# Attention and mixture-of-experts kernel: k prepared ahead of q, launch constants cleared by VectorE, launch results spread over more PSUM banks

## The chip, the cores and the metric

The kernel runs on one core of one Trainium2 chip. The metric is the device time of one execution in microseconds (us), as the median of several runs. The core has five engines that this text names: TensorE (PE in the profile, with its weight loads as PEld), VectorE (DVE), ScalarE (ACT), GpSimd (POOL) and SyncE (SP), which here only issues transfers.

## The reference

Three stages, of which the change touches the first:

```
q_bits = (einsum(q, proj) > 0); k_bits = (einsum(k, proj) > 0)     # 6 bits per row
mask   = q_bucket[:, :, :, None] == k_bucket[:, :, None, :]
scores = where(mask, q @ k.T / sqrt(64), -1e9)
attn   = softmax(scores) @ v                    # 2 x 8 heads, 768 rows of 64
x      = two of eight experts for each of 1536 rows of 512 (relu between 1024 wide)
out    = (h - tanh(h)) @ w_out, h = x @ w_in    # 512 -> 2048 -> 512
```

## The kernel before

There are 16 heads and each is worked in 6 steps, 96 in all. Every engine has its own hand-written order, and semaphores hold the engines together. A step `g` of the main loop belongs to 128 rows of q of one head; `r` is the step's number within a pass of two heads (0 to 11). The first pass is written out, passes 1 to 3 are a loop, and passes 4 to 7 are written out again (`over_heads`, L285).

A head has to be prepared before its scores. The preparation has six steps too, `s = 6h + p`: each takes 256 rows of q or k. PE turns them (`first_turn` L1117 at launch, `turn` L1129 later), ACT copies the turned values out of PSUM to one of two buffers `raw` (`raw_copy` L686), POOL rounds them to a high part (`split` L539, the copy of L481) and takes the low part as a difference (L550; at launch DVE does that, `first_lo` L857). PE multiplies both parts by `proj` (`bit_values` L1148, the matmuls of L1157 and L1158), and DVE makes bits of the result (`bits` L865). For k POOL has more to do: `set_k_rows` (L552) copies the high part of k into the other operand and then puts the bits, times a penalty, beside it. With that the mask comes out of the score product itself.

Before the change `p` 0 to 2 are q and `p` 3 to 5 are k. `scores` (L1160) of the first step of a head waits until all three pieces of q have their bits and all three of k their rows (L1163 and L1164 are that `if`). In the main loop step `g` issues, on PE: scores of `g + 2`, the turned probabilities of `g` (L1179), a turn of `s = g + 10`, at even `r` the product with v (L1189), at odd `r` the turning of o (L1198), then the bit values of `s = g + 9`. POOL does in the same step: `split(g + 9)`, `set_k_rows(g + 8)` where that is k, at even `r` `place_o` (L581), and in passes 4 to 7 at `r` 5 and 11 half a piece of expert weights (`split_piece` L564: a copy and a difference of 128x1024). `split` of the first piece of a head overwrites what the head two before used, and so waits for that head's last scores.

At launch POOL clears and fills the constants first (L484 to L537), and PE and DVE wait for all of them (`route_consts` 15). Then nine preparation steps are done, then scores 0 and 1, then the loop begins. In these nine steps the turned values go to the banks of scores (`sc_ps`), and the bit values of all of them to the second half of the one bank `prep_ps`, so each waits for the bits of the step before. SP loads q and then k of a head, each twice side by side (L388), and later heads' loads queue behind pieces of weights (`load_piece`, L402).

```
            for s in range(9):
                split(s, s % 6, s // 6, s // 6)
                if 5 <= s < 8:
                    set_k_rows(s - 2, s - 2, 0, 0)
```

Of the kernel before, what the change touches and what calls it, by code (L numbers as in the profile page):

```python
# [21 lines left out]
F32 = mybir.dt.float32  # L22
# [24 lines left out]
def build(nc, q, k, v, proj, w_gate, w_noise, noise, w1, w2, w_in, w_out, out):  # L47
# [37 lines left out]
    with ctx:  # L85
# [146 lines left out]
        first_q, head_in = sem("first_q_loaded"), [sem("head_in0"), sem("head_in1")]  # L232
# [10 lines left out]
        zero_sem, zero_fill, route_in, route_consts = sem("zeros_made"), sem("pad_rows_zeroed"), sem("route_inputs"), sem("route_consts")  # L243
# [32 lines left out]
        ys_v = y_slots.rearrange("(t p) d -> t p d", p=P)  # L276

# [99 lines left out]
        def _(sp):  # L377
# [3 lines left out]
            def load_head(it, u):  # L381
                h = 2 * it + u

                if not (isinstance(it, int) and it == 0):
                    sp.wait_ge(turned, NT * (h - 1))
                for dst, src in ((q_in, q_v), (k_in, k_v)):
                    for c in range(2):
                        sp.dma_start(dst[:, u, :, c, :], src[bass.ds(h, 1)].rearrange("o p i d -> (o p) i d")).then_inc(  # L388
                            first_q if dst is q_in and isinstance(h, int) and h == 0 else head_in[u], 16)
# [26 lines left out]
            sp.wait_ge(zero_sem, 1)  # L416
# [59 lines left out]
        def _(pool):  # L476
            G = nc.gpsimd
            def copy(dst, src, by=1.0):
# [11 lines left out]
            pool.wait_ge(consts_sem, 4)  # L490
# [7 lines left out]
            pool.wait_ge(consts_sem, 6)  # L498
            G.affine_select(out=q_off[:], in_=q_off[:], compare_op=ALU.is_ge, fill=0.0, base=D + 2 * BITS - 1,
                            pattern=[[0, 1]], channel_multiplier=-1).then_inc(consts_sem, 1)  # L500
            pool.wait_ge(proj_in_sem, 32)
            copy(proj_hi[:], proj_in[:]).then_inc(consts_sem, 1)
            pool.wait_ge(consts_sem, 8)
            for c in range(2):
# [7 lines left out]
            G.memset(turn_w[:, :, 0:D], 0.0).then_inc(route_consts, 1)  # L512
            G.memset(lg[:], 0.0).then_inc(route_consts, 1)
            G.iota(iota_e[:], pattern=[[1, E]], base=0, channel_multiplier=0, allow_small_or_imprecise_dtypes=True).then_inc(route_consts, 1)
            G.iota(iota_t[:], pattern=[[P, TT]], base=0, channel_multiplier=0, allow_small_or_imprecise_dtypes=True).then_inc(route_consts, 1)
            G.iota(iota_s[:], pattern=[[1, SLOT_TILES]], base=0, channel_multiplier=0, allow_small_or_imprecise_dtypes=True).then_inc(route_consts, 1)
            G.memset(ones[:], 1.0).then_inc(route_consts, 1)
            G.memset(tri[:], 1.0).then_inc(route_consts, 1)
            G.memset(keep[:], 1.0).then_inc(route_consts, 1)
            G.memset(ones_e[:], 1.0).then_inc(route_consts, 1)  # L520
            pool.wait_ge(route_consts, 10)

            G.affine_select(out=tri[:], in_=tri[:], compare_op=ALU.is_gt, fill=0.0, base=0,
                            pattern=[[1, P]], channel_multiplier=-1).then_inc(route_consts, 1)

            G.memset(iota_t[:, 0:1], -1.0).then_inc(route_consts, 1)

            G.memset(keep[:, :, 0:1], 0.0).then_inc(route_consts, 1)

            G.iota(lanes[:], pattern=[[1, P]], base=0, channel_multiplier=0, allow_small_or_imprecise_dtypes=True)  # L530
            G.iota(slot_tiles[:], pattern=[[1, SLOT_TILES]], base=0, channel_multiplier=0, allow_small_or_imprecise_dtypes=True)
            G.iota(token_ids[:].rearrange("p (c t) -> p c t", c=2), pattern=[[0, 2], [P, TT]], base=0, channel_multiplier=1,
                   allow_small_or_imprecise_dtypes=True).then_inc(token_consts, 1)
            for half in range(2):
                G.affine_select(out=turn_w[:, :, 0:D], in_=turn_w[:, :, 0:D], compare_op=ALU.not_equal, fill=1.0, base=-half * D,
                                pattern=[[0, H], [-1, D]], channel_multiplier=1).then_inc(route_consts, 1)
                pool.wait_ge(route_consts, 14 + half)  # L537

            def split(s, p, par, h):  # L539

                hi, lo = (k2, k1) if p >= 3 else (q1, q2)
# [10 lines left out]
            def set_k_rows(s, p, par, h):  # L552

                cols = slice(p % 3 * PAIR, (p % 3 + 1) * PAIR)
                n = 3 * h + p - 3
                pool.wait_ge(bits_sem, s + 1)
                pool.wait_ge(split_sem, s + 1 if isinstance(s, int) and s == STEPS - 1 else s + 2)
# [125 lines left out]
        def _(act):  # L683
            A = nc.scalar

            def raw_copy(s, p, src=prep_ps[:, 0:PAIR]):  # L686
                act.wait_ge(turned, s + 1)
                after(act, split_sem, s - 1)
                A.activation(raw[:, p % 2, :], src, ACT.Copy, scale=SCALE if p < 3 else 1.0).then_inc(raw_sem, 1)
# [32 lines left out]
            for s in range(10):  # L722
                raw_copy(s, s % 6, sc_ps[:, s // 2 % 2, s % 2, 0:PAIR])
# [703 lines left out]
```

## Time and profile before

| | |
|---|---|
| median of 3 runs | 1001.39 us (997.52 to 1002.56) |
| the profiled execution | 1002.32 us, span 1000.5 us |
| PE busy | 931.8 us, 93% of the span |
| POOL / DVE / ACT busy | 505.0 / 435.6 / 365.9 us |
| mean granted clock of PE | 0.981 |
| share of PE in the chain that ended last | 69% |

A row of a timeline gives start, duration, engine, line, operation, written tile and read tiles, shapes and count; in brackets the idle time of that engine just before, and what ended it. Durations of one row may overlap the start of the next on PE, since matmuls are pipelined.

### The profile page before, as it was taken

To read this page: it belongs to the slowest core of one execution; us is meant where nothing else is said; L and a number is where in the kernel's file an instruction comes from. 1 tells how busy PE (TensorE), PEld (TensorE's weight loads), DVE (VectorE), ACT (ScalarE), POOL (GpSimd) and SP (SyncE) were. 2 spreads that over 40 slices of the span, in tenths; PEclk is the share of its full clock that TensorE was granted. 3 is DMA by queue.
4 is the path that set the end of the run, shared out by engine and by line. 5 is a ranking of instruction groups with operands and counts; after the bars stand their busy time and mean duration, and the time that the engine had idled before them with its cause. 6 is when DMAs were issued, how large, how long until landed. Compare 5 with 4: busy or idle time off the path is not lost.

```text
span 1000.5 us, 16940 instructions
## 1 busy us (share of the span) xinstructions
PE 931.8 (93%) x5082; PEld 759.1 (76%) x5083; DVE 435.6 (44%) x839; ACT 365.9 (37%) x790; POOL 505.0 (50%) x627
## 2 busy tenths in 40 slices
PE   4999999998899469999999999999799999999997
PEld 3777777776677358888888888888688888887886
DVE  3677777777678642452222222221334323332222
ACT  2577677766666412222222222221132222222221
POOL 5355555676676266987982837378693100000000
PEclk9999999999999869999999999999799999999999
DMA  7323113303400415778662515152531101101001
GB/s 189 116 48 73 39 42 76 104 33 90 122 10 10 147 53 181 265 234 305 226 217 76 194 57 209 46 207 105 191 119 50 43 1 46 40 0 43 1 1 43
DMA packets 101915, 101.30 MB, mean 101 GB/s; under 512 B 69664, under 2 KB 69664, under 8 KB 101344
## 3 DMA queue, kind: packets, MB, share of 16 engines
q1 hardware_dynamic: 90112, 72.74, 23.6%
q0 software_dynamic: 4400, 14.42, 4.6%
q10 hardware_dynamic: 7344, 13.37, 3.7%
q8 instruction: 34, 0.56, 0.2%
q14 instruction: 25, 0.20, 0.1%
HBM read 78.24 MB, written 22.28 MB: 100 GB/s over the span
## 4 chain that ended last, share of the span: by engine, by line
PE 69%; DVE 4%; POOL 3%; issue 2%; DMA 2%; SPq 1%; ACT 1%; POOLq 0%; DVEq 0%; ACTq 0%
PE h_ps L1277 5%; PE h_ps L1279 5%; PE h_ps L1278 5%; PE y_ps L1326 5%; PE y_ps L1324 5%; PE y_ps L1325 5%; PE d_ps L1398 4%; PE d_ps L1400 4%; PE d_ps L1399 4%; PE g_ps L1375 4%; PE g_ps L1377 4%; PE g_ps L1376 4%; PE o_ps L1189 3%; PE ht_ps L1309 2%; PE sc_ps L1168 2%
## 5 line engine op out<-in xcount | busy, mean ns | idle before, releaser
L574 POOL TENSOR_TENSOR w<-w_raw,w 128x1024 fp32r<-128x1024 f32 x80 | 191.8, 2398 | 6.7
L1036 DVE TENSOR_TENSOR ht_lo<-ht_ps,ht_hi 128x512 fp32r<-128x512 f32 x56 | 36.1, 686 | 221.8 <-ACT ht_hi L783 221.8
L481 POOL TENSOR_SCALAR w<-w_raw 128x1024 fp32r<-128x1024 f32 x80 | 85.6, 1070 | 92.0 <-PE y_ps L1326 72.4
L852 DVE TENSOR_REDUCE one_max<-sc_ps 128x1 f32<-128x768 f32 x96 | 91.9, 957 | 24.1 <-PE sc_ps L1168 21.6
L695 ACT ACTIVATE probs<-sc_ps,stats 128x768 f32<-128x768 f32 x96 | 95.3, 993 | 14.0 <-DVE stats L854 12.9
L1168 PE MATMUL sc_ps<-k,q 128*128 128x384 f32 x384 | 87.4, 351 | 10.6 <-DVE q L869 5.7
L1277 PE MATMUL h_ps<-w,xt_hi 128*128 x224 | 91.1, 407 | 0.1
L1324 PE MATMUL y_ps<-w,ht_hi 128*128 x224 | 88.0, 393 | 2.2 <-DVE ht_lo L1036 2.2
L792 ACT ACTIVATE y_sb<-y_ps 128x512 f32<-128x512 f32 x28 | 16.7, 598 | 198.8 <-PE y_ps L1326 198.8
L1279 PE MATMUL h_ps<-w,xt_lo 128*128 x224 | 88.4, 395 | 0.0
L1278 PE MATMUL h_ps<-w,xt_hi 128*128 x224 | 88.0, 393 | 0.0
L1325 PE MATMUL y_ps<-w,ht_hi 128*128 x224 | 87.8, 392 | 0.0
L1326 PE MATMUL y_ps<-w,ht_lo 128*128 x224 | 87.6, 391 | 0.0
L1179 PE MATMUL pt_ps<-ident,probs 128*128 128x128 f32 x576 | 81.7, 276 | 4.3 <-DVE turned_p L879 4.3
L1168 PEld LDWEIGHTS sc_ps<-k,q 128*128 128x128 f32 x384 | 65.4, 195 | 14.9 <-DVE q L869 7.1
L1398 PE MATMUL d_ps<-w,g_hi 128*128 128x512 f32 x192 | 74.9, 390 | 1.9 <-DVE g_lo L1104 1.9
L1375 PE MATMUL g_ps<-x2t,w 128*128 128x512 f32 x192 | 75.7, 394 | 0.7 <-DVE x2t L1095 0.7
L1376 PE MATMUL g_ps<-x2t,w 128*128 128x512 f32 x192 | 74.8, 390 | 0.0
L1377 PE MATMUL g_ps<-x2t,w 128*128 128x512 f32 x192 | 74.8, 390 | 0.0
L1400 PE MATMUL d_ps<-w,g_lo 128*128 128x512 f32 x192 | 74.7, 389 | 0.0
L1399 PE MATMUL d_ps<-w,g_hi 128*128 128x512 f32 x192 | 74.7, 389 | 0.0
L1179 PEld LDWEIGHTS pt_ps<-ident,probs 128*128 128x128 f32 x576 | 68.4, 142 | 8.4 <-DVE turned_p L879 6.1
(192 smaller groups left out, 1766.4 us busy)
## 6 DMA issues: line engine op xcount, KB each, us to landing
w_raw<-in_moe_w SPq DMA_DIRECT2D x32, 1024.0 KB, 5.1
y_slots<-y_sb ACTq DMA_DIRECT2D x28, 256.0 KB, 2.1
x_slots<-x_sb SPq DMA_DIRECT2D x26, 256.0 KB, 3.1
q_in<-in_q SPq DMA_DIRECT2D x32, 192.0 KB, 3.1
k_in<-in_k SPq DMA_DIRECT2D x32, 192.0 KB, 3.5
xg<-x_slots ACTq DMA_DIRECT2D x23, 256.0 KB, 3.4
w_raw<-in_moe_w_in SPq DMA_DIRECT2D x4, 1024.0 KB, 4.7
w_raw<-in_moe_w_out SPq DMA_DIRECT2D x4, 1024.0 KB, 5.4
```

Source lines behind the costliest of these rows:

```text
L574: G.tensor_tensor(lo, src, hi.bitcast(F32), ALU.subtract).then_inc(w_sem, 1)
L1168: last = T.matmul(sc_ps[:, c, j, 0:HALF], st[:, par, i * P:(i + 1) * P], mv[:, par, j * HALF:(j + 1) * HALF], start=first, stop=not first)
L1179: last = T.transpose(pt_ps[:, j, i * P:(i + 1) * P], probs[:, c, n * P:(n + 1) * P], ident[:])
L1277: T.matmul(h_ps[:, j, :], xt_hi[:, par, cols], w[:, bass.ds(half_of + a, BANK)], start=c == 0, stop=False)
L1278: T.matmul(h_ps[:, j, :], xt_hi[:, par, cols], w[:, bass.ds(half_of + WBLK + a, BANK)], start=False, stop=False)
L1279: last = T.matmul(h_ps[:, j, :], xt_lo[:, par, cols], w[:, bass.ds(half_of + a, BANK)], start=False, stop=c == DC - 1)
L1324: T.matmul(y_ps[:, par, :], ht_hi[:, cols], w[:, bass.ds(mine + c * DM, DM)], start=c == 0, stop=False)
L1325: T.matmul(y_ps[:, par, :], ht_hi[:, cols], w[:, bass.ds(mine + WBLK + c * DM, DM)], start=False, stop=False)
L1326: last = T.matmul(y_ps[:, par, :], ht_lo[:, cols], w[:, bass.ds(mine + c * DM, DM)], start=False, stop=c == FC - 1)
L1375: T.matmul(g_ps[:, n % 3, :], wh, hi[:, c, :], start=c == 0, stop=False)
L1376: T.matmul(g_ps[:, n % 3, :], wh, lo[:, c, :], start=False, stop=False)
L1398: T.matmul(d_ps[:, j, :], g_hi[:, f % 2, cols], wh, start=f == 0, stop=False)
```

## The change

Preparation steps `p` 0 to 2 are now k and 3 to 5 are q, on all engines, and SP loads k ahead of q. Nine constants are cleared by DVE at the head of its program (`cleared`); POOL keeps the three on which `ident` and the bit offsets rest, and its tables for routing (`route_table`) move into the first four steps of the loop. PE no longer waits for them at launch. Turns of the launch go to three banks, the two of turned probabilities and that of o (`first_turn_at`); bit values of the launch alternate between two banks (`bits_at`). Scores 0 come between bit values 4 and 5, scores 1 at the end; the `row_max` of scores 0 comes after bits 6. Scores at `i` 0, 2 and 4 wait only for the piece of q that they read. Nothing changes behind the attention stage, except that DVE waits once for the routing tables.

```diff
+        def bits_at(s):
+            return sc_ps[:, 1, 1, 0:PAIR] if isinstance(s, int) and s < 9 and s % 2 else prep_ps[:, PAIR:]
+        def first_turn_at(s):
+            return o_ps[:, 0:PAIR] if s % 3 == 2 else pt_ps[:, s % 3, 0:PAIR]
...
-                for dst, src in ((q_in, q_v), (k_in, k_v)):
+                for dst, src in ((k_in, k_v), (q_in, q_v)):
...
-            G.memset(x_sb[:, TT - 1, :], 0.0).then_inc(zero_sem, 1)
-            G.memset(one_max[:], 1.0).then_inc(route_consts, 1)
-            G.memset(proj_st[:].bitcast(F32), 0.0).then_inc(consts_sem, 1)
...
+            pool.wait_ge(cleared, 9)
             pool.wait_ge(proj_in_sem, 32)
...
-            G.memset(turn_w[:, :, 0:D], 0.0).then_inc(route_consts, 1)
-            G.memset(lg[:], 0.0).then_inc(route_consts, 1)
...
+            def route_table(i):
+                if i == 0:
+                    G.affine_select(out=tri[:], in_=tri[:], compare_op=ALU.is_gt, fill=0.0, base=0,
+                                    pattern=[[1, P]], channel_multiplier=-1).then_inc(route_consts, 1)
...
+                elif i == 1:
+                    G.iota(lanes[:], pattern=[[1, P]], base=0, channel_multiplier=0, allow_small_or_imprecise_dtypes=True)
...
+                else:
+                    half = i - 2
...
+                    G.affine_select(out=turn_w[:, :, 0:D], in_=turn_w[:, :, 0:D], compare_op=ALU.not_equal, fill=1.0, base=-half * D,
+                                    pattern=[[0, H], [-1, D]], channel_multiplier=1).then_inc(route_consts, 1)
...
-                hi, lo = (k2, k1) if p >= 3 else (q1, q2)
+                hi, lo = (k2, k1) if p < 3 else (q1, q2)
...
-                if 5 <= s < 8:
+                if 2 <= s < 5:
                     set_k_rows(s - 2, s - 2, 0, 0)
             pool.wait_ge(split_sem, 9)
+            set_k_rows(6, 0, 1, 1)
+            set_k_rows(7, 1, 1, 1)
...
-                    if not (last and r + 8 >= 12) and (r + 8) % 6 >= 3:
+                    if not (last and r + 8 >= 12) and (r + 8) % 6 < 3:
                         set_k_rows(g + 8, (r + 8) % 6, (r + 8) // 6 % 2, 2 * it + (r + 8) // 6)
+                    if first and r < 4:
+                        route_table((r + 2) % 4)
...
-            dve.wait_ge(consts_sem, 7)
-            dve.wait_ge(route_consts, 15)
+            for dst, value in ((x_sb[:, TT - 1, :], 0.0), (one_max[:], 1.0), (proj_st[:].bitcast(F32), 0.0), (turn_w[:, :, 0:D], 0.0),
+                               (lg[:], 0.0), (ones[:], 1.0), (tri[:], 1.0), (keep[:], 1.0), (ones_e[:], 1.0)):
+                V.memset(dst, value).then_inc(cleared, 1)
...
-            row_max(0, 0)
+                if s == 6:
+                    row_max(0, 0)
             row_max(1, 1)
...
-                if isinstance(s, int) and (s < 9 or s == STEPS - 1):
+                if isinstance(s, int) and s < 9:
+                    bits_read(s - 2, (p - 2) % 6, h if p >= 2 else h - 1)
...
                 if i == 0:
-                    pe.wait_ge(qbits_sem, 3 * h + 3)
                     pe.wait_ge(kfix_sem, 6 * h + 6)
+                if i % 2 == 0:
+                    pe.wait_ge(qbits_sem, 3 * h + i // 2 + 1)
...
-            pe.wait_ge(proj_sem, 4)
-            pe.wait_ge(route_consts, 15)
             for s in range(12):
                 if s < 10:
                     first_turn(s, s % 6, s // 6)
+                if s == 3:
+                    pe.wait_ge(proj_sem, 4)
                 if s >= 3:
                     bit_values(s - 3, (s - 3) % 6, (s - 3) // 6, (s - 3) // 6)
+                if s == 7:
+                    scores(0, 0, 0)
+            bits_read(7, 1, 1)
+            scores(1, 1, 0)
             pe.wait_ge(raw_sem, 10)
-            scores(0, 0, 0)
-            scores(1, 1, 0)
```

The order on PE at launch, from the bit values of the sixth step on (L1157 and L1158 are the bit values, L1126 a turn, L1168 scores). Before:

```order
L1157 MATMUL prep_ps<-k,proj_st 128x256 [waits k_bits,split_made]
L1158 MATMUL prep_ps<-k,proj_st 128x256
L1126 MATMUL sc_ps<-ident,k_in 128x128 [waits raw_copied]
L1126 MATMUL sc_ps<-ident,k_in 128x128
L1157 MATMUL prep_ps<-q,proj_st 128x256 [waits k_bits,split_made]
L1158 MATMUL prep_ps<-q,proj_st 128x256
L1157 MATMUL prep_ps<-q,proj_st 128x256 [waits q_bits,split_made]
L1158 MATMUL prep_ps<-q,proj_st 128x256
L1157 MATMUL prep_ps<-q,proj_st 128x256 [waits q_bits,split_made]
L1158 MATMUL prep_ps<-q,proj_st 128x256
L1168 MATMUL sc_ps<-k,q 128x384 [waits k_rows_set,q_bits,raw_copied]
```

And with the change (L1171 and L1172 bit values, L1138 a turn, L1183 scores):

```order
L1183 MATMUL sc_ps<-k,q 128x384 [waits q_bits,k_rows_set]
L1183 MATMUL sc_ps<-k,q 128x384 x3
L1138 MATMUL o_ps<-ident,k_in 128x128 [waits raw_copied]
L1138 MATMUL o_ps<-ident,k_in 128x128
L1171 MATMUL sc_ps<-q,proj_st 128x256 [waits q_bits,split_made]
L1172 MATMUL sc_ps<-q,proj_st 128x256
L1138 MATMUL pt_ps<-ident,q_in 128x128 [waits raw_copied]
L1138 MATMUL pt_ps<-ident,q_in 128x128
L1171 MATMUL prep_ps<-k,proj_st 128x256 [waits q_bits,split_made]
L1172 MATMUL prep_ps<-k,proj_st 128x256
L1171 MATMUL sc_ps<-k,proj_st 128x256 [waits q_bits,split_made]
L1172 MATMUL sc_ps<-k,proj_st 128x256
```

The first scores moved ahead of bit values 5 to 8, and bit values go to two tiles in turn.

POOL in the first pass, steps `r` 3 to 5, where PE comes to the first scores of the second head (step 4). L481 is the high part or a copy of `set_k_rows`, L550 the low part, L586 and L587 `place_o`. Before:

```order
L481 TENSOR_SCALAR q<-raw 128x256 [waits scored,k_rows_set,raw_copied]
L550 TENSOR_TENSOR q<-raw,q 128x256 [waits hi_made]
L481 TENSOR_SCALAR k<-k 64x256 [waits bit_values,split_made]
L481 TENSOR_SCALAR k<-kbits 64x256 [waits k_bits,k_rows_set]
L481 TENSOR_SCALAR q<-raw 128x256 [waits scored,k_rows_set,raw_copied]
L550 TENSOR_TENSOR q<-raw,q 128x256 [waits hi_made]
L586 TENSOR_TENSOR lg<-lg,scaled_o 128x32 [waits outputs_scaled]
L587 TENSOR_TENSOR x_sb<-scaled_o,ones_e 128x2x64
L481 TENSOR_SCALAR q<-raw 128x256 [waits raw_copied,scored]
L550 TENSOR_TENSOR q<-raw,q 128x256 [waits hi_made]
```

With the change (L489, L552, L588 and L589 are the same four):

```order
L489 TENSOR_SCALAR k<-raw 128x256 [waits raw_copied,scored]
L552 TENSOR_TENSOR k<-raw,k 128x256 [waits hi_made]
L489 TENSOR_SCALAR k<-k 64x256 [waits bit_values,split_made]
L489 TENSOR_SCALAR k<-kbits 64x256 [waits k_bits,k_rows_set]
L588 TENSOR_TENSOR lg<-lg,scaled_o 128x32 [waits outputs_scaled,k_rows_set]
L589 TENSOR_TENSOR x_sb<-scaled_o,ones_e 128x2x64
L489 TENSOR_SCALAR k<-raw 128x256 [waits raw_copied,scored]
L552 TENSOR_TENSOR k<-raw,k 128x256 [waits hi_made]
L489 TENSOR_SCALAR k<-k 64x256 [waits bit_values,split_made]
L489 TENSOR_SCALAR k<-kbits 64x256 [waits k_bits,k_rows_set]
```

Before, a `set_k_rows` lay between the split that waits for scores and the next one, and it was the one that the next head's first scores need. Now the rows of k follow in steps 4, 5 and 6 (and 10, 11 and 0), for scores six steps later.

## Rows read from the trace of the kernel before

**Rows 1.** Tile sc_ps on PE: what ended its idle time (us, times).
```profile
  DVE q L869: 5.7, 8
  POOL k L481: 3.8, 6
```

**Rows 2.** Timeline of PE at the first scores of the fourth head, and after them.
```profile
77.50 0.86 PE L1168 MATMUL sc_ps<-k,q 128*128 128x384 f32 x4
79.92 0.38 PE L1157 MATMUL prep_ps<-q,proj_st 128*128 128x256 f32 x1
81.10 0.97 PE L1168 MATMUL sc_ps<-k,q 128*128 128x384 f32 x4 [0.68 <-POOL k L481]
84.32 0.39 PE L1157 MATMUL prep_ps<-q,proj_st 128*128 128x256 f32 x1
84.66 0.87 PE L1168 MATMUL sc_ps<-k,q 128*128 128x384 f32 x4
```

**Rows 3.** Timeline of POOL in the same stretch.
```profile
78.57 0.41 POOL L481 TENSOR_SCALAR q<-raw 128x256 fp32r<-128x256 f32 x1 [1.88 <-PE sc_ps L1168]
79.06 0.73 POOL L550 TENSOR_TENSOR q<-raw,q 128x256 fp32r<-128x256 f32 x1
79.97 0.40 POOL L481 TENSOR_SCALAR k<-k 64x256 fp32r<-64x256 f32 x1 [0.18 <-issue]
80.57 0.40 POOL L481 TENSOR_SCALAR k<-kbits 64x256 fp32r<-64x256 f32 x1 [0.20 <-POOL k L481]
```

**Rows 4.** Timeline of PE at launch and in the first two steps of the loop.
```profile
9.21 1.51 PE L1126 MATMUL sc_ps<-ident,q_in 128*128 128x128 f32 x6 [9.21 <-POOL turn_w L535]
...
23.65 0.55 PE L1157 MATMUL prep_ps<-q,proj_st 128*128 128x256 f32 x1 [0.68 <-DVE q L869]
...
28.05 1.65 PE L1168 MATMUL sc_ps<-k,q 128*128 128x384 f32 x4 [1.08 <-ACT probs L695]
...
32.54 1.48 PE L1168 MATMUL sc_ps<-k,q 128*128 128x384 f32 x4
```

**Rows 5.** Timeline of POOL at launch, and its first work of the loop.
```profile
1.97 0.29 POOL L491 TENSOR_SCALAR_AFFINE_SELECT ident<-ident 128x128 f32<-128x128 f32 x1 [0.24 <-POOL proj_st L489]
4.90 0.20 POOL L508 TENSOR_TENSOR proj_st<-proj_in,proj_hi 64x6 fp32r<-64x6 f32 x1
5.16 0.53 POOL L512 MEMSET turn_w<- 128x512 f32 x1
7.48 1.47 POOL L535 TENSOR_SCALAR_AFFINE_SELECT turn_w<-turn_w 128x512 f32<-128x512 f32 x2
...
32.02 0.41 POOL L481 TENSOR_SCALAR k<-raw 128x256 fp32r<-128x256 f32 x1 [7.92 <-ACT raw L689]
```

**Rows 6.** Transfers issued from 2 to 3 us: what, KB each, us from issue to landing.
```profile
q_in<-in_q SPq DMA_DIRECT2D x2, 192.0 KB, 2.8
```

**Rows 7.** Half a piece of weights on POOL in pass 5.
```profile
239.64 1.05 POOL L481 TENSOR_SCALAR w<-w_raw 128x1024 fp32r<-128x1024 f32 x1
240.78 2.37 POOL L574 TENSOR_TENSOR w<-w_raw,w 128x1024 fp32r<-128x1024 f32 x1
```

**Rows 8.** PE and DVE over the same half piece.
```profile
239.53 0.86 PE L1168 MATMUL sc_ps<-k,q 128*128 128x384 f32 x4
241.95 0.86 PE L1168 MATMUL sc_ps<-k,q 128*128 128x384 f32 x4
246.44 0.86 PE L1168 MATMUL sc_ps<-k,q 128*128 128x384 f32 x4
...
239.73 0.49 DVE L869 TENSOR_SCALAR q<-prep_ps,q_off 64x256 fp32r<-64x256 f32 x1 [1.12 <-PE prep_ps L1158]
...
241.94 1.23 DVE L854 SCALAR_TENSOR_TENSOR stats<-one_max 128x2 f32<-128x2 f32 x1
```

**Rows 9.** A turn on PE that waits for a load queued behind a piece of weights, and that piece's issue.
```profile
229.81 0.44 PE L1136 MATMUL prep_ps<-ident,q_in 128*128 128x128 f32 x2 [1.21 <-DMA k_in<-in_k]
...
221.38 0.38 SPq L406 DMA_DIRECT2D w_raw<-in_moe_w  x1
```

More of the change, by code:

```diff
@@ L517, in _ @@
[L517 to L526, printed above, removed]
@@ L534, in _ @@
[L534 to L537, printed above, removed]
+            def route_table(i):
+                if i == 0:
+                    G.affine_select(out=tri[:], in_=tri[:], compare_op=ALU.is_gt, fill=0.0, base=0,
+                                    pattern=[[1, P]], channel_multiplier=-1).then_inc(route_consts, 1)
+                    pool.wait_ge(route_consts, 3)
+                    G.memset(iota_t[:, 0:1], -1.0).then_inc(route_consts, 1)
+                    G.memset(keep[:, :, 0:1], 0.0).then_inc(route_consts, 1)
+                elif i == 1:
+                    G.iota(lanes[:], pattern=[[1, P]], base=0, channel_multiplier=0, allow_small_or_imprecise_dtypes=True)
+                    G.iota(slot_tiles[:], pattern=[[1, SLOT_TILES]], base=0, channel_multiplier=0, allow_small_or_imprecise_dtypes=True)
+                    G.iota(token_ids[:].rearrange("p (c t) -> p c t", c=2), pattern=[[0, 2], [P, TT]], base=0, channel_multiplier=1,
+                           allow_small_or_imprecise_dtypes=True).then_inc(token_consts, 1)
+                else:
+                    half = i - 2
+                    if half:
+                        pool.wait_ge(route_consts, 4)
+                    G.affine_select(out=turn_w[:, :, 0:D], in_=turn_w[:, :, 0:D], compare_op=ALU.not_equal, fill=1.0, base=-half * D,
+                                    pattern=[[0, H], [-1, D]], channel_multiplier=1).then_inc(route_consts, 1)
@@ L554, in set_k_rows @@
                 cols = slice(p % 3 * PAIR, (p % 3 + 1) * PAIR)
-                n = 3 * h + p - 3
+                n = 3 * h + p
                 pool.wait_ge(bits_sem, s + 1)
-                pool.wait_ge(split_sem, s + 1 if isinstance(s, int) and s == STEPS - 1 else s + 2)
+                pool.wait_ge(split_sem, s + 2)
                 copy(k1[0:D, par, cols], k2[0:D, par, cols].bitcast(F32)).then_inc(kfix_sem, 1)
@@ L688, in raw_copy @@
                 after(act, split_sem, s - 1)
-                A.activation(raw[:, p % 2, :], src, ACT.Copy, scale=SCALE if p < 3 else 1.0).then_inc(raw_sem, 1)
+                A.activation(raw[:, p % 2, :], src, ACT.Copy, scale=1.0 if p < 3 else SCALE).then_inc(raw_sem, 1)
             def softmax_exp(g, r):
@@ L923, in link @@
                 dve.wait_ge(chain, links[0])
+            dve.wait_ge(route_consts, 8)
             dve.wait_ge(o_turned, PAIRS)
@@ L1119, in first_turn @@
                 if s == 0:
-                    pe.wait_ge(first_q, 32)
+                    pe.wait_ge(first_k, 32)
                 elif p == 0 or s == 3:
                     pe.wait_ge(head_in[par], loaded(par, 0))
-                after(pe, raw_sem, s - 3)
-                src = k_in if p >= 3 else q_in
+                after(pe, raw_sem, s - 2)
+                src = k_in if p < 3 else q_in
                 for c in range(2):
-                    last = T.transpose(sc_ps[:, s // 2 % 2, s % 2, c * P:(c + 1) * P], src[:, par, 2 * (p % 3) + c].rearrange("p c d -> p (c d)"), ident[:])
+                    last = T.transpose(first_turn_at(s)[:, c * P:(c + 1) * P], src[:, par, 2 * (p % 3) + c].rearrange("p c d -> p (c d)"), ident[:])
                 last.then_inc(turned, 1)
             def turn(s, p, par, it, h):
-                src = k_in if p >= 3 else q_in
+                src = k_in if p < 3 else q_in
                 if p == 0:
@@ L1156, in bit_values @@
                     pe.wait_ge(raw_sem, s + 2)
-                T.matmul(prep_ps[:, PAIR:], proj_st[:], hi[:, par, cols], start=True, stop=False)
-                T.matmul(prep_ps[:, PAIR:], proj_st[:], lo[:, par, cols], start=False, stop=True).then_inc(bits_sem, 1)
+                T.matmul(bits_at(s), proj_st[:], hi[:, par, cols], start=True, stop=False)
+                T.matmul(bits_at(s), proj_st[:], lo[:, par, cols], start=False, stop=True).then_inc(bits_sem, 1)
             def scores(g, r, h):
@@ L1229, in body @@
                             pe.wait_ge(route_in, 80)
+                            pe.wait_ge(route_consts, 5)
                         n = (r - 3) // 2
```

47 lines of the change are left out of this document (23 added, 24 removed).

## The prediction

> **What bounds the kernel now.** I read the page first: PE is busy 93% of the span and is most of the chain that ended last, so only idle time of PE, or work of PE, can be had. Then I asked where PE sits idle ahead of the tile that the change is about. In the attention stage it waits 14 times for the first scores of a head, 9.5 us in all [rows 1]. The view names DVE's bits of q for eight of them and POOL's rows of k for six. The timelines settle which it is. At the fourth head POOL ends the last copy of k's rows at 80.97 [rows 3] and PE starts scores at 81.10 [rows 2]; the reader is to see that these two are 0.13 apart. The rows of k are late because POOL first had to wait for the scores of the step before (77.50 to 78.36), then split q (from 78.57 to 79.79), and only then came the two copies of 0.40 with 0.2 between. So the chain is scores, split, rows of k, next scores, in one short step.
>
> The launch is the second place. PE does nothing until 9.21, and what it waits for is POOL's `turn_w` [rows 4], 7.48 + 1.47 = 8.95 [rows 5]; neither the transfer nor `ident` needs that long. From 9.21 to 28.05, where the third scores start, PE, ACT, POOL and DVE hand small pieces to each other.
>
> **The boundary of heads.** From bit values to scores it is 84.66 - 84.32 = 0.34 us where nothing is late, and 81.10 - 79.92 = 1.18 at the boundary [rows 2]: 0.84 is lost, somewhat more than the 0.68 of idle time that the row shows, as matmuls overlap. With k first, the rows of k of a head are made in steps 4, 5 and 6 of the head before, six steps before use, and scores ask only for the q piece that they read. The wait goes at all 14: **-11.8 us**. What is late next in that step is the bit values themselves, which still wait for the split that waits for scores (split ends 79.79, bit values start 79.92); that wait stays, with k in place of q, and I count nothing for it.
>
> POOL then has the copies in other steps. Beside the split (0.41 + 0.73) and a gap of 0.08 they cost 0.40 + 0.20 + 0.40 and about 0.2 of waiting, 1.2 us [rows 3]. `place_o` at even steps is two smaller operations; by the nearest row they are at most 0.40 each, and I take 0.65 for both. So POOL works 3.1, 2.4 and 3.1 us, 8.6, in three steps in which PE works 3.56 (84.66 - 81.10), 2.42 (241.95 - 239.53) and 3.56, 9.5 [rows 2, 8]. That fits, with 0.9 to spare.
>
> **The half pieces of weights.** It does not fit where a half piece of 1.05 + 2.37 lies in the middle of the three, in passes 4 to 6, six times (in pass 7 nothing is prepared behind it). Let S be the start of the scores of step 5, 239.53 in the row. Before, the half piece runs from S + 0.1 to S + 3.6 [rows 7], holds up DVE's tiny `stats` for 1.23 us until its end, and the step after takes 246.44 - 241.95 = 4.49 in place of 3.56 [rows 8]: 0.93 lost. Now the copies for k stand ahead of it. They need DVE's bits, ready at S + 0.7 [rows 8]; the second copy is over at S + 1.35, and the half piece at S + 4.87. The split behind it ends at S + 6.1, and PE wants it for bit values 3.22 after the start of an even step (84.32 - 81.10), at S + 5.6: 0.5 lost. The next split has a pair of copies and a `place_o` before it and ends 1.2 + 0.65 + 1.2 later, at S + 9.15. PE then starts step 7 at S + 6.5 and wants it 2.08 later (2.42 less the 0.34 of above): 0.6 lost. DVE's `stats` falls in the gap between POOL's two long operations and holds nobody. Together 1.1 in place of 0.93: +0.2 at four of the six, **+0.8 us**.
>
> At the other two, the end of the half piece lets SP load the next piece of weights (issued 221.38) and the next head's q and k queued behind it; PE waits 1.21 for them at 229.81 [rows 9], once more in pass 6. The way from that issue to the turn is a fixed 8.4 us, and the half piece ends 4.87 - 3.62 = 1.25 later against S, so PE is 1.25 later each: **+2.5 us**.
>
> **The launch.** Taken away for PE: POOL's constants. What is then last is the load of k: the first two loads are issued at 2.08 and about 2.7 and need 2.8 us [rows 6], so PE starts at 5.6 in place of 9.21, -3.6. `ident` is ready at 2.26 and `proj_st` at 5.10 [rows 5], both in time. DVE's nine memsets are in no row. Bounds: nothing, and nine times POOL's largest, 0.53 for 128x512 [rows 5], 4.8 us. Only two of the nine are that large, so I take half, over by 3.3, before POOL has finished its own; at the upper end they would end at 5.6 and delay only `proj_st`, which takes POOL 1.5 and is wanted at 8.0, by the first bit values. POOL's tables moved to steps 0 to 3 are 1.47 for `turn_w` and a few smaller ones, in a stretch before which POOL was idle for 7.92 us [rows 5]: nothing.
>
> After the start the nine preparation steps took 14.4 us to the last bit values at 23.65 [rows 4], each handing bit values to bits and back through one bank. Two banks break that. But in the first three steps POOL now sets rows of k between splits (0.41 + 1.2 + 0.2 = 1.8 each), the 1.5 us of scores 0 stand inside, and at the end scores 1 wait for bits 7, those for the rows of k of step 6, and those for the low part of step 8, which DVE does only after `row_max` (1.1 us). Followed, scores 2 start 18.5 us after PE's first turn, against 28.05 - 9.21 = 18.84 before [rows 4]: -0.3. Ends: +1.5 (each of the three hand-overs 0.6 late) and -2.5 (each of five later steps 0.5 shorter, as its bits, 0.49 in rows 8, leave the loop). Launch: **-3.9 us**.
>
> **The clock.** The same four matmuls of scores take 1.48 us at 32.54 [rows 4] and 0.86 later [rows 2, 8]: in the launch PE runs at the lower of its two levels, 1.2 and 2.4 GHz, which the page's line on the granted clock does not mark. An even step takes 32.54 - 28.05 = 4.49 there and 3.56 later, a fifth less. I let the rise stay at the same step of the work. Bounds: it stays at the same time (4 us more of work at the low level, +0.8), or it comes before any of the 20 us from the first turn on (a fifth of them, -4).
>
> The Trainium skill (TensorE: Matmul & The Clock Gate, the part on the warm-up) says that the rise follows how long PE has been busy and not how many matmuls it did. By that rule a denser launch may bring it some steps earlier, and the sum would be some 2 to 4 us lower.
>
> **Sum.** -11.8 + 0.8 + 2.5 - 3.9 = -12.4. Against the profiled execution of 1002.32 (span 1000.5 and 1.8 around it) that is 989.9; the median of the runs, 1001.39, is 0.9 below that execution, which gives 989.0. I say **989.0**. Behind attention all stages wait for its end, by semaphores, so nothing takes the gain back.
>
> **Rivals.**
>
> A. *The half pieces cost more.* DVE's `stats` misses the gap and stands until the half piece ends, at S + 4.9; then the copy of turned probabilities holds PE in step 6 for some 1.7 us more, of which 0.6 pays for the second split's wait. Six times 1.1: 995.6. For it: `stats` stood for 1.23 in the row. Against: it comes 0.5 us ahead of the gap, and POOL's copies shift it.
>
> The Trainium skill (SBUF — State Buffer, on the shared port pair) states that of a VectorE and a GpSimd operation that need this pair the one that starts second waits for the whole of the other. By that rule, rival A hangs on the order of the two; the row of 1.23 us for two elements a partition agrees.
>
> B. *The boundary keeps a wait of another kind.* PE comes 0.84 earlier, and probabilities or turned values are not there. If half is lost 14 times, +5.9: 995. For it: each engine's order is fixed, so one late result holds all behind it. Against: by rows 1 only two names end PE's idle time here, and DVE and ACT are busy 44% and 37% of the span.
>
> C. *The clock rises early*, as bounded above: 985 to 987.
>
> D. *POOL becomes the bound, slower than before.* POOL's 8.6 us against 9.5 of PE has 0.9 to spare. If waits for bits stretch the three steps to 10.6 or more, each head loses over 1.1 us and the gain of 15.8 is spent; at 11 it is 1007. Against: bits are ready 0.7 after a step starts, and POOL can pick up a split early, as nothing lies between it and the wait for scores now.
>
> E. *The change does not do what it says at the boundary:* the view names DVE's bits of q for eight of the 14, and if what lay behind both is a third result, only the launch is left: 997.5. Against: the 0.13 between POOL's end and PE's start.
>
> **Chances.** The forecast, 986.5 to 992.5, 0.58. A 0.13, B 0.08, C 0.12, D 0.03, E 0.06. The range 983.5 to 996 leaves out D, E and a little of A, B and C, 0.17 in all. Faster by over 0.5% (5 us, which a measurement of this kernel can tell from no change) is below 996.4: forecast, C and nearly all of A and B, 0.88. Within 0.5%: E and the rest, 0.09. Slower 0.03.
>
> **What would show it.** PE's first turn at 5.5 to 5.7. No idle time of PE ahead of the first scores of a head, and 0.34 from bit values to them. In passes 4 to 6 PE waits for POOL's low part at steps 6 and 7 in place of DVE's copy, and some 2.4 us for a transfer twice. PE still waiting at the boundary, or a first turn after 6.5, would make the forecast wrong.

## The result, and the profile after

The changed kernel takes 990.46 us (median, 988.69 to 991.04) against 1001.11 of the kernel before beside it: a ratio of 0.9896, 95% interval 0.9867 to 0.9925. The profiled execution took 990.34 us, with a span of 988.6.

The page of the changed kernel: the span, the busy time of the engines and PE's granted clock in 40 slices.
```profile
span 988.6 us, 16959 instructions
PE 925.9 (94%) x5082; PEld 756.4 (77%) x5083; DVE 435.6 (44%) x848; ACT 365.2 (37%) x790; POOL 501.6 (51%) x618
PEclk9999999999999689999999999999899999999999
```

To see where 12 us of span went, I take the start of the first scores of a head on PE in both traces:

| first scores of head | before | after | difference |
|---|---|---|---|
| 1 | 43.30 | 34.66 | -8.64 |
| 3 | 81.10 | 70.46 | -10.64 |
| 8 | 175.57 | 160.54 | -15.03 |
| 10 | 214.20 | 197.89 | -16.31 |
| 11 | 236.01 | 221.91 | -14.10 |
| 12 | 255.84 | 241.34 | -14.50 |
| 13 | 277.66 | 266.15 | -11.51 |
| 15 | 315.36 | 303.85 | -11.51 |
| last `d_ps` starts | 995.0 | 983.1 | -11.9 |

The gain grows by about 0.9 a head, and then 2.2 and 3.0 of it are lost between heads 10 and 11 and between 12 and 13.

**The boundary.** What ended PE's idle time ahead of `sc_ps` in the changed kernel (us, times), the view of [rows 1]:
```profile
  DVE kbits L879: 1.3, 1
  DVE q L869: 0.3, 1
  DVE k L869: 0.2, 1
```
The 14 waits are gone; the three that are left are of the launch. PE's timeline at the first scores of the fourth head, against [rows 2]:
```profile
67.71 0.87 PE L1183 MATMUL sc_ps<-k,q 128*128 128x384 f32 x4
...
70.12 0.38 PE L1171 MATMUL prep_ps<-k,proj_st 128*128 128x256 f32 x1
...
70.46 0.95 PE L1183 MATMUL sc_ps<-k,q 128*128 128x384 f32 x4
```
From bit values to scores it is 0.34, as forecast, and the step before the boundary takes 70.46 - 67.71 = 2.75 in place of 81.10 - 77.50 = 3.60. Over heads 1 to 8, (15.03 - 8.64) / 7 = 0.91 is gained at each.

**The launch.** PE's timeline in the changed kernel (against [rows 4]):
```profile
5.98 1.09 PE L1138 MATMUL pt_ps<-ident,k_in 128*128 128x128 f32 x4 [5.98 <-DMA k_in<-in_k]
...
14.00 1.62 PE L1183 MATMUL sc_ps<-k,q 128*128 128x384 f32 x4
...
17.52 0.42 PE L1171 MATMUL sc_ps<-k,proj_st 128*128 128x256 f32 x1 [0.19 <-DVE k L869]
17.77 0.28 PE L1172 MATMUL sc_ps<-k,proj_st 128*128 128x256 f32 x1
19.56 0.39 PE L1171 MATMUL prep_ps<-k,proj_st 128*128 128x256 f32 x1 [1.51 <-DVE k L869]
19.78 0.28 PE L1172 MATMUL prep_ps<-k,proj_st 128*128 128x256 f32 x1
21.35 2.93 PE L1183 MATMUL sc_ps<-k,q 128*128 128x384 f32 x8 [1.29 <-DVE kbits L879]
```
The first turn waits for a load now, at 5.98, somewhat later than the 5.5 to 5.7 that the prediction gave. The row of eight matmuls is scores 1 and scores 2 together, so scores 2 start at its middle, about 22.8; before it was 28.05. The lengths show the clock's level: L1172 takes 0.42 or 0.28, and scores 0.86 or some 1.5 for four. The granted clock is 1.00 from 17.6 to 21.0, is back at 0.50 until 24.4, by the end of the two waits of 1.51 and 1.29, and then stays at 1.00 until 215; before, PE was at the low level at 32.54 still, until 36.6. DVE's nine memsets, not in any row of before, took 0.06 to 0.48 each and are over at 2.78.

**The half pieces.** POOL's timeline in the changed kernel (against [rows 7]; the scores of step 5 start at S = 201.34 here), and DVE's `stats` in the same stretch:
```profile
201.91 0.40 POOL L489 TENSOR_SCALAR k<-k 64x256 fp32r<-64x256 f32 x1 [0.18 <-POOL k L552]
202.49 0.41 POOL L489 TENSOR_SCALAR k<-kbits 64x256 fp32r<-64x256 f32 x1 [0.18 <-POOL k L489]
203.09 1.04 POOL L489 TENSOR_SCALAR w<-w_raw 128x1024 fp32r<-128x1024 f32 x1 [0.19 <-POOL k L489]
204.22 2.37 POOL L576 TENSOR_TENSOR w<-w_raw,w 128x1024 fp32r<-128x1024 f32 x1
...
203.56 0.58 DVE L860 SCALAR_TENSOR_TENSOR stats<-one_max 128x2 f32<-128x2 f32 x1
```
and what ended PE's idle time in the main loop (us in total, times, longest):
```profile
PE prep_ps L1171 <- POOL q L552: 6.6, 12, 0.7
PE prep_ps L1148 <- DMA q_in<-in_q: 5.4, 2, 2.9
PE o_ps L1204 <- DMA v_in<-in_v: 0.9, 2, 0.4
```
The piece ends at 206.59, S + 5.25. Behind each of the six half pieces PE waits for POOL's low part twice, 0.68 and 0.38: the two steps that span it take 4.41 and 3.03 where they took 4.47 and 2.43, 0.54 more.

**The late loads.** PE's timeline, and the issue of the piece of weights ahead of these loads on SP:
```profile
215.21 0.44 PE L1148 MATMUL prep_ps<-ident,k_in 128*128 128x128 f32 x2 [2.50 <-DMA q_in<-in_q]
216.09 2.83 PE L1204 MATMUL o_ps<-turned_p,v_in 128*64 128x256 f32 x12 [0.44 <-DMA v_in<-in_v]
...
206.61 0.38 SPq L414 DMA_DIRECT2D w_raw<-in_moe_w  x1
```
SP issues the next piece at 206.61, right behind POOL's end, and the turn that needs the loads queued behind it starts 8.60 later ([rows 9]: 229.81 - 221.38 = 8.43). The twelve matmuls of L1204 take 2.83 here and 1.51 at 65.92: the level fell 0.4 after the wait had ended (granted clock 0.57 from 215 to 219). The second late load, in pass 6, is alike: issue at 250.07, turn at 259.36 after a wait of 2.89, and 2.83 for L1204. From issue to turn it is 9.29 there, and 8.26 in the kernel before.

### The profile page after: what moved, and what is told of

Same layout as the page of the kernel before. It is cut to its first block, busy times and chain, and to the rows that moved or that the text cites. A ratio compares the mean times of both kernels' runs of the same rounds, so it can differ in the third digit from the quotient of the medians.

```text
span 988.6 us, 16959 instructions
## 1 busy us (share of the span) xinstructions
PE 925.9 (94%) x5082; PEld 756.4 (77%) x5083; DVE 435.6 (44%) x848; ACT 365.2 (37%) x790; POOL 501.6 (51%) x618
## 4 chain that ended last, share of the span: by engine, by line
PE 61%; DVE 3%; POOL 2%; issue 1%; DMA 1%; ACT 1%; POOLq 0%; DVEq 0%; ACTq 0%
PE h_ps L1295 5%; PE h_ps L1297 5%; PE h_ps L1296 5%; PE y_ps L1344 5%; PE y_ps L1342 5%; PE y_ps L1343 5%; PE d_ps L1416 4%; PE d_ps L1418 4%; PE d_ps L1417 4%; PE g_ps L1393 4%; PE g_ps L1395 4%; PE g_ps L1394 4%; PE ht_ps L1327 2%; PE xgt_ps L1285 1%; POOL w L576 1%
## 5 line engine op out<-in xcount | busy, mean ns | idle before, releaser
L489 POOL TENSOR_SCALAR w<-w_raw 128x1024 fp32r<-128x1024 f32 x80 | 85.4, 1068 | 92.9 <-PE y_ps L1344 74.0
L701 ACT ACTIVATE probs<-sc_ps,stats 128x768 f32<-128x768 f32 x96 | 95.3, 992 | 11.8 <-DVE stats L860 11.0
L1183 PE MATMUL sc_ps<-k,q 128*128 128x384 f32 x384 | 85.7, 346 | 1.3 <-DVE kbits L879 1.3
L1194 PE MATMUL pt_ps<-ident,probs 128*128 128x128 f32 x576 | 79.2, 273 | 0.9 <-DVE turned_p L886 0.9
L1204 PE MATMUL o_ps<-turned_p,v_in 128*64 128x256 f32 x576 | 75.4, 398 | 1.7 <-DMA v_in<-in_v 0.9
L1116 DVE TENSOR_TENSOR g_lo<-g_sb,g_hi 128x512 fp32r<-128x512 f32 x48 | 36.3, 756 | 79.0 <-ACT g_hi L828 79.0
```

## The experiments

All were timed beside the kernel before; each ratio is to it. "After" is the changed kernel.

### The launch's order undone, and the launch alone

`e1` is after with the launch's bits in one bank, and scores 0 and 1 and `row_max` of 0 at the launch's end:
```diff
-            return sc_ps[:, 1, 1, 0:PAIR] if isinstance(s, int) and s < 9 and s % 2 else prep_ps[:, PAIR:]
+            return prep_ps[:, PAIR:]
-                if s == 7:
-                    scores(0, 0, 0)
-            bits_read(7, 1, 1)
-            scores(1, 1, 0)
             pe.wait_ge(raw_sem, 10)
+            scores(0, 0, 0)
+            scores(1, 1, 0)
```


> The changed kernel (990.5) with its launch order taken back: bit values of the launch all in one bank, scores 0 and 1 and row_max 0 at the end of the launch; the constants stay with VectorE and k stays first. Theory 1 (the order of the launch is worth 2.0 us and brings PE's full clock some 2.4 us' worth earlier): 994 to 995.5, and the two L1171/L1172 matmuls keep 0.55 and 0.41 us until the loop. Theory 2 (the clock rises a fixed time after PE starts, whatever the order): 992 to 993, with short matmuls before the first scores. First scores of heads 2 to 15 without a wait under both.

Measured: 990.26 us, ratio 0.9893 (0.9876 to 0.9911). No theory expected this: the new order seems worth nothing. The trace tells why. Scores 2 do start later, 25.15 in place of 22.8, so the order is worth 2.4 there. But in both traces the high level comes, and stays, at 24.4, so that here the whole of step 2 runs at it (2.69, and 3.62 after), and the first scores of head 1, at 36.09, are only 1.43 later than after. Of this, 1.23 is made good at the late load of step 64, which takes 6.82 in place of 8.05: PE did not fall to the low level there, though its wait was as long. PE's timeline of this kernel:
```profile
216.75 0.44 PE L1147 MATMUL prep_ps<-ident,k_in 128*128 128x128 f32 x2 [2.54 <-DMA q_in<-in_q]
217.72 1.52 PE L1201 MATMUL o_ps<-turned_p,v_in 128*64 128x256 f32 x12 [0.53 <-DMA v_in<-in_v]
```
At the second late load it did fall, as after. What is left is too small for these runs.

`e2` is the kernel before with the constants alone: DVE clears them, and POOL's `route_table` stands in the first four steps, as in the change; q stays first.
```diff
+                V.memset(dst, value).then_inc(cleared, 1)
...
-            pe.wait_ge(route_consts, 15)
```


> The kernel before (1001.1) with only the constants moved: VectorE's nine clears, POOL's routing tables in the first four steps, PE not waiting for them; q stays first and the launch order stays. Theory 1: PE starts at about 6.0 where it was 9.21 and all behind it is 3.2 us earlier: 997 to 998.5; the 14 waits for k's rows stay, 9.5 us. Theory 2 (POOL's tables in the loop run into the rows of k of steps 1 to 3 and take the gain back): 1000 to 1001.5.

Measured: 999.33, ratio 0.9978 (0.9959 to 0.9997), ten runs from 994.69 to 1001.73; the profiled one has a span of 997.5. The time lies between the ranges of the two theories; PE's start, 5.64, and the 14 waits of the boundary, which stand, are as theory 1 has them. The first scores of head 1 come at 38.95, 4.35 before those of the kernel before, but 3.2 of that is lost at the two late loads: PE waits 1.26 and 1.71 there, for 1.21 and 1.06 in the kernel before, and behind both it is at the low level (granted clock 0.50 from 226.5 to 229.8 and from 270.9 to 274.2), which it is not in the kernel before. From `e2` to `e1` it is 2.86 more at head 1: the one boundary 0.87, steps 2 and 3, at the high level in `e1` and at the low one in `e2`, 3.06 (2.69 and 2.13 in place of 4.49 and 3.39), less 1.07, as scores 2 start later in `e1`, with rows of k made in the launch.

### Half pieces three steps away

`e3` is after with one number changed:
```diff
-                    if isinstance(it, int) and it >= SPLIT_FROM and r % 6 == 5:
+                    if isinstance(it, int) and it >= SPLIT_FROM and r % 6 == 2:
```


> The changed kernel with POOL's half pieces of weights in steps 2 and 8 in place of 5 and 11, where POOL waits some 3.2 us for scores. Theory 1 (half pieces cost only because splits stand behind them, and the late loads only because the half piece ends late): steps 56 to 87 lose their six times 1.56 us and twice 4.6 to 5.1 us: 971 to 974. Theory 2 (a half piece costs PE 0.9 us wherever it stands, through the port that it shares with VectorE): 977 to 979, with PE waiting for turned_p. Theory 3 (the loads are bound by their own queue and not by the half piece): 981 or more.

Measured: 976.63, ratio 0.9753 (0.9733 to 0.9773), 13.8 below after, and in none of the three ranges. In the main loop theory 1 holds: the steps of 4.41 and 3.03 take 3.46 and 2.42, those of the late loads 3.46 in place of 8.05 and 8.54, and a half piece costs 0.18 where it now lies. At step 90 it is 18.5 ahead. PE's waits for POOL in this kernel:
```profile
PE prep_ps L1171 <- POOL k L552: 1.1, 6, 0.2
```
But 1.5 of it is gone at the first `d_ps`, and 3.5 us more are given back at the start of the dense stage (PE):
```profile
687.34 1.62 PE L1361 MATMUL d_ps<-tail_hot,xt_hi 128*128 128x512 f32 x4 [2.91 <-ACT xt_hi L808]
692.20 2.07 PE L1364 MATMUL d_ps<-tail_hot,xt_lo 128*128 128x512 f32 x4 [3.25 <-DVE xt_lo L1103]
```
From `d_ps` to the first `g_ps` it is 14.9 us, and 11.4 after.

### The same edit in the kernel before

`e10` is the kernel before with the edit of `e3`:
```diff
-                    if isinstance(it, int) and it >= SPLIT_FROM and r % 6 == 5:
+                    if isinstance(it, int) and it >= SPLIT_FROM and r % 6 == 2:
```


> The kernel before with one number changed: the half pieces of weights stand in POOL's steps with r % 6 == 2 in place of 5. Nothing is left out. Theory 1 (a half piece costs only where POOL's rows of k stand around it, and the late loads come from it too, whatever the order of q and k): the six steps fall from 4.47 to about 3.56 (-5.5), the two steps with late loads from 5.4 to 3.6 (-3.7), and some 3 to 4.5 of the sum are given back at the start of the dense stage, as in e3_pieces_at_step2: 995 to 998. Theory 2 (in the kernel before k's copies already fill the step of the boundary, so a half piece two steps ahead of them makes POOL late there): the boundary waits grow by 1 us or more six times, and the time is 1000 to 1004.

Measured: ratio 1.0041 (1.0017 to 1.0066). The ten runs fall into two groups, four from 1000.01 to 1002.00 and six from 1006.87 to 1008.82, with the median, 1007.09, in the upper one; the profiled run is of the upper group (1008.22). So theory 2's range, 1000 to 1004, holds for the lower group alone. The cause that it names is in the trace, one wait ahead of the place: the waits for the bits and rows of the boundary are what they were (9.5 us), and another one stands in front of them. PE's timeline of this kernel at the boundary of head 9:
```profile
190.62 0.86 PE L1168 MATMUL sc_ps<-k,q 128*128 128x384 f32 x4
...
194.38 0.39 PE L1157 MATMUL prep_ps<-q,proj_st 128*128 128x256 f32 x1 [1.45 <-POOL q L550]
194.61 0.28 PE L1158 MATMUL prep_ps<-q,proj_st 128*128 128x256 f32 x1
195.59 1.05 PE L1168 MATMUL sc_ps<-k,q 128*128 128x384 f32 x4 [0.71 <-DVE q L869]
196.44 1.48 PE L1179 MATMUL pt_ps<-ident,probs 128*128 128x128 f32 x6
```
The half piece follows two copies for k on POOL and makes the split behind it late; PE waits 1.45 for it, six times (8.7 us), then 0.71 for the bits as before. Behind the first of these (steps 53 and 54) the level fell as well: 1.48 for six turned probabilities in place of 0.82. It fell behind the third too (1.6 and 1.4 us in the step after), and again at step 90. Steps 89 and 90 are 3.6 longer than before. Against that stand the half pieces' steps (4.47, now 3.46) and those of the late loads (5.4, now 3.45). So the same edit costs 0.4% with q first and gives 1.4% with k first. Why the runs fall into two groups was not tried; the upper six have a mean granted clock of 0.976 and the lower four of 0.978 to 0.982, so falls of the level as in this trace may be a part of it, and the trace shows the upper group alone.

### The loads first

`e4` is after with SP's order changed:
```diff
-            load_piece(2)
             load_pair(SPLIT_FROM + 2)
-            load_piece(3)
+            load_piece(2)
             load_pair(SPLIT_FROM + 3)
+            load_piece(3)
```


> The changed kernel with SP issuing the loads of heads 12 to 15 ahead of pieces 2 and 3 of weights, half pieces still in steps 5 and 11. Theory 1 (PE's waits of 2.5 and 2.9 us for transfers, the waits for v and the slow matmuls right behind them all come from this queue order): the two long steps of 8.05 and 8.54 us become 3.5: 980 to 982, and the six half pieces still cost 0.5 us more than before. Theory 2 (transfers of that stretch are late by bandwidth, whatever the order): 987 to 990.

Measured: 981.63, ratio 0.9807 (0.9787 to 0.9827). Steps 64 and 76 take 3.46 and 3.45, the half pieces cost what they did. The two steps are 9.7 us shorter than after, and the time 8.8; 3.9 of the 9.7 the kernel before had too (5.41 and 5.44 in place of 3.46). That is theory 1, in its steps and in time.

### The launch once more: PE kept busy, and `row_max` later

`e5` is after with nine turns on PE ahead of its first, and `e7` is after with one place changed in DVE's launch:
```diff
             pe.wait_ge(ident_sem, 1)
+            for _ in range(9):
+                T.transpose(prep_ps[:, 0:P], ident[:], ident[:])
```
```diff
-                bits(s, s % 6, s // 6, s // 6)
-                if s == 6:
+                if s == 7:
                     row_max(0, 0)
+                bits(s, s % 6, s // 6, s // 6)
```


> The changed kernel with nine turns of ident into an unused slice of prep_ps ahead of PE's first turn, in the 5.98 us in which PE otherwise stands (nothing is left out or changed in the results). Theory 1 (the launch is held by the hand-overs between engines, the clock's level only sets how long PE's own pieces take): the matmuls of the launch turn short (0.28 for L1172 in place of 0.42) before 13 us, scores 2 start 1 to 2 us earlier than 22.8, and since the level no longer falls ahead of scores 2, another 0.5 to 1: 988 to 989. Theory 2 (PE's low level is what makes the launch long): scores 2 start 3 to 4 us earlier and the time is 986 to 987.5. Theory 3 (the rise does not follow what PE did before its first turn): the short matmuls start at 17.3 as in the changed kernel and the time is 990 to 991.5.

> The changed kernel with row_max of scores 0 one place later in DVE's launch order: not right behind the bits of step 6 but behind the low part of step 8, so that k's rows of step 7 no longer wait for it (1.1 us). Theory 1 (the wait of 1.29 us ahead of scores 2, after which the clock falls back, comes of row_max in DVE's order): PE's two waits of 1.51 and 1.29 us at 19.56 and 21.35 shrink by 1 us or more together, scores 2 start 0.8 to 1.2 earlier, the level stays high, and 0.5 more comes of that: 988.5 to 989.5. Theory 2 (another result is as late as row_max, the probabilities of step 0, which ACT makes from the row maxima): the wait only moves to the turns of probabilities behind scores 2, and the time is 990 to 991.

Measured: 991.51 (ratio 0.9895, 0.9873 to 0.9917) and 989.05 (0.9878, 0.9862 to 0.9895). The nine turns ran from 1.67 to 3.85, and the matmuls are short from 13.38 on; but so they are with `row_max` moved and no such turns, and in `e3`, whose launch is that of after. PE's timeline of the kernel with `row_max` moved (`e7`):
```profile
13.37 0.39 PE L1171 MATMUL prep_ps<-q,proj_st 128*128 128x256 f32 x1 [0.34 <-DVE q L869]
...
17.88 0.39 PE L1171 MATMUL prep_ps<-k,proj_st 128*128 128x256 f32 x1 [0.48 <-DVE k L869]
...
19.67 2.83 PE L1183 MATMUL sc_ps<-k,q 128*128 128x384 f32 x8 [1.29 <-DVE kbits L879]
```
The level fell back in both of them, to 0.50 from 19.7 with the nine turns and from 19.8 without, about the end of the waits. With the nine turns it was low until 29.9, without them until 23.2, and with them head 1 came 1.39 later than after: the early rise was lost to that fall. What the level is worth here can be read from steps 2 and 3: 4.32 and 3.40 in `e5`, where it is low in both, and 2.69 and 2.14 in `e1`, where it is high in both. None of the three theories for that run holds; its time is nearest to theory 3's. With `row_max` later one wait is 0.48 in place of 1.51, the other stays, 1.29; head 1 comes 1.75 earlier. That is theory 1 in time, but one of its two waits is untouched and the level did not stay high. The intervals of these two and of after overlap, so the difference rests on the traces.

### The pieces put together

`e8` is `e3` and `e7` together, `e6` is `e3`, `e7` and `e5`, and `e9` is `e8` with one more edit at the start of the dense stage:
```diff
                 combine(0, j)
-                if j == 1:
+                if j == 0:
                     for b in range(2):
                         dve.wait_ge(tail_hi_sem, b + 1)
```


> The changed kernel with the half pieces in steps with r % 6 == 2 (as in e3_pieces_at_step2, 976.6) and row_max as in e7_rowmax. Theory 1: the two gains are in different stretches and add, 974.5 to 975.5. Theory 2 (what the launch gains is given back at the start of the dense stage, where a transfer by the clock of the queues holds DVE, as half of the gain in e3 was): 976 to 977.

> Half pieces in steps with r % 6 == 2, row_max later, and the nine turns of ident ahead of PE's first turn. Theory 1: all three gains add: 972.5 to 974.5. Theory 2 (the start of the dense stage gives the launch's gains back): 975.5 to 977.

> The changed kernel with the half pieces in steps with r % 6 == 2, row_max later (both as in e8_early_rowmax, 974.9) and, at the start of the dense stage, xt_lo one place earlier in DVE's order: behind the first gathered tile instead of the second, as PE's second group of d_ps needs xt_lo but not the gathered tile. Theory 1 (the 2.3 to 3.3 us in which PE waits for xt_lo at 691 come of DVE standing at the second gather): the wait is gone, the clock of d_ps stays high or is back sooner, d_ps to g_ps takes 11 to 12 us in place of 14.4: 971 to 973. Theory 2 (the gathered tiles themselves bound it, as PE needs them 32 matmuls later, at L1368): the wait moves there, 974 to 975.5.

Measured: `e8` 974.94 (ratio 0.9732, 0.9716 to 0.9748), `e6` 972.72 (0.9724, 0.9708 to 0.9740), `e9` 969.92 (0.9696, 0.9670 to 0.9723). `e8` is in the range of its theory 1, that the two gains add, but the traces show little of the launch's: it is 0.77 ahead of `e3` at head 1 and 0.62 at step 90, and the intervals of the two overlap. `e6` is in the range of its theory 1, but not by its reason: head 1 starts at 32.98, and at 32.91 in the kernel with `row_max` alone; most of what it had in addition to `e8` (2.4 of 3.6) lies at the start of the dense stage, where the second gathered tile came earlier (DVE takes it up at 686.52, and at 689.13 in `e8`). `e9` is below both of its theories. PE does not wait for `xt_lo` in it:
```profile
684.55 1.80 PE L1361 MATMUL d_ps<-tail_hot,xt_hi 128*128 128x512 f32 x4 [3.90 <-ACT xt_hi L808]
686.16 1.91 PE L1364 MATMUL d_ps<-tail_hot,xt_lo 128*128 128x512 f32 x4
...
694.38 0.50 PE L1393 MATMUL g_ps<-x2t,w 128*128 128x512 f32 x1 [0.74 <-DVE x2t L1107]
```
Nor does it stand at the gathered tiles, so theory 2 falls; from `d_ps` to `g_ps` it is 9.8 us, and 14.4 in `e8`. How much of these 4.6 is the edit is not separated: the second gathered tile came earlier here too (687.26), and the intervals of `e9` and `e8` just overlap. This kernel computes all that the reference does and is 3.0% faster than the kernel before and, by the two ratios, 2.0% faster than the changed one.

## Why the prediction was right, and where it missed

The main mechanism, the wait at the boundary and where POOL's work falls without it, was right; what the clock does at launch and behind a late load was not. The sum came within 0.4 us of the profiled execution (989.9 for 990.34), the forecast within 1.5 us of the median. That closeness is in part luck, for the misses of its terms cancel:

| term | predicted | in the traces |
|---|---|---|
| boundary of heads | -11.8 | -12.9 (14 times 0.91 to 0.95) |
| half pieces, four | +0.8 | +2.2 (0.54 each) |
| the two with a late load behind | +2.5 | +7.1 (steps 62 to 64: 3.15; 74 to 76: 3.92) |
| launch, PE's start | -3.6 | -3.2 (9.21 to 5.98) |
| launch, order and steps | -0.3 | -2.0 at scores 2 (18.84 from the first turn, now 16.8) |
| clock | 0 | -2.4 (steps 2 to 4: 4.49, 3.41, 3.72, now 3.62, 2.12, 3.46) |
| sum | -12.4 | -11.2 by these rows; -11.5 at head 15, -11.9 at the end |

- *The boundary.* Right in kind and place, and in what is late next: nothing there. The 0.84 was mis-sized by 0.07, since it was read at one head.
- *The half pieces.* The places were right: POOL's low part at steps 6 and 7, with `stats` in the gap between POOL's two long operations. The row of DVE (`stats` takes 0.58 at 203.56 and ends with POOL's first operation at 204.13) refutes rival A. The start was mis-sized: POOL's first copy for k begins only at S + 0.57, the piece ends at S + 5.25 and not S + 4.87, and so step 5's loss against 3.56 is 0.85 and not 0.5. Step 6 loses the 0.6 forecast. The 3.56 is itself a step at a boundary; `e3` and `e10` show 3.46 for this step with no half piece in it, so the half piece cost 1.0 before, where the prediction has 0.93, and costs 1.55 now. The two pieces with a late load behind them have the same two waits (4.38 and 3.03; 4.40 and 3.33), and I took them as hidden in the wait for the load.
- *The late loads.* The chain from POOL's end over SP's issue to the turn was right, and its length nearly at the first (8.60 for 8.43), but the way is not the fixed one of the prediction: at the second it is 9.29, for 8.26 before, and why is open. The piece ends 5.25 - 3.62 = 1.63 later against S and not 1.25, so PE is 1.8 later at the first and 2.7 at the second. What the term left out is the price behind the wait: after standing 2.5 and 2.9 us PE worked at the low level, and L1204 cost 2.83 - 1.52 = 1.31 more each time. Together 3.1 and 4.0, for the 3.15 and 3.92 measured. This price is not certain: in `e1` PE stood 2.54 us at the first load and kept the high level.
- *The launch.* The order was followed and was too pessimistic by 1.7 us; `e1` puts it at 2.4 at scores 2. It is worth almost nothing at the end, as its gain is of the size of what the clock takes or gives in a single execution.
- *The clock.* "I let the rise stay at the same step of the work" was the wrong choice within its own bounds, +0.8 to -4: rival C's early rise happened, and the losses above hid it. The high level came at 36.6 us in the kernel before, at 31.9 with the constants alone (`e2`), and at 24.4, to stay, with k first, in the old order of the launch (`e1`) as in the new. That k first brings it from 31.9 to 24.4 is what these traces show; what in that launch does it is open.

Rivals B and E fall with the three rows on `sc_ps`, and D with the time. D's mechanism comes true in `e10`, in the other kernel: POOL has no room there in the step of the boundary.

The Trainium skill (TensorE: Matmul & The Clock Gate, Part 1) says that the moment of the rise differs from run to run of one kernel, as the chip's own looks at PE's activity are not tied to the kernel's start. By that rule the clock's term could never be one number. The rows agree: up to 13.4 us the changed kernel and `e7` issue the same work at nearly the same times, and L1171 at 13.4 takes 0.58 in the one and 0.39 in the other.

The Trainium skill (SBUF — State Buffer, on the shared port pair) states that of a VectorE and a GpSimd operation that both need this pair the one that starts second waits for the whole of the other. The row agrees: `stats` ends with POOL's first operation, at 204.14 and 204.13, after 0.58 us where 0.16 is usual, in the gap that rival A says it would miss.

## What to carry to other kernels

When work is moved into other steps, look at which steps it leaves free: the change itself gave 1.0%, and the periodic POOL work that it had left in what were now its fullest steps was worth 1.4% more, by one number, which in the old order costs time. Behind a long wait of PE (2.5 us here) allow for matmuls at the low clock too, here half of the wait again (1.31 for 2.50), as a cost that comes in some executions and not in others. And where a gain upstream does not arrive at the end, read the first rows of the next stage: an engine may stand in its own order at a transfer that its consumer doesn't need yet, as DVE did ahead of `xt_lo`.

## What was not expected of the hardware

- One launch, instruction for instruction, had the high level from 12.1 us in `e3` and from 17.6 after, and that made 0.4 us at head 1 (34.30 and 34.66); with `row_max` later it was 13.0 in `e7` and 17.9 in `e8`, and 0.6 us (32.91 and 33.53). A fall follows in all four, at 18.9, 21.0, 19.8 and 21.3. An early rise is worth what it keeps.
- After waits of 1.5 and 1.3 us with 0.5 of work between them PE was back at the low level at launch, and after 0.5 and 1.3 in `e7`, while a single wait of 0.7 at each of 14 boundaries never brought it there. In between the length of the wait does not decide: of six waits of 1.46 in `e10`, each with one of 0.7 behind it, two were followed by a fall; the level fell behind 1.26 in `e2` and stayed behind 2.54 in `e1`.
- The nine turns ahead of the launch in `e5` brought the high level no earlier: 12.8 us, for 12.1 in `e3` with the same launch and no such turns. A longer stay at the low level followed, until 29.9 for 25.7 there.
